# Tile 0's keys and queries in four whole-row transfers instead of eight half-row ones, and one zero product more

### Which function is being tuned?

```python
# q, k, v: (2, 8, 768, 64); n_global = 8, n_local = 96
scores = q @ k.T / 8 - slope[h] * dist         # dist: distance, or n_local for far global keys
scores = where(is_global | is_local, scores, -1e9)
a      = softmax(scores);  x = (a @ v) as (1536, 512)
h      = x @ w_in (512 x 1024);  solu = h * softmax(h)
x      = layernorm(solu) * gain @ w_out (1024 x 512)
h      = x @ moe2_w_in (512 x 2048);  out = silu(h) @ moe2_w_out (2048 x 512)
```

### What was edited?

The two halves of each unit of tile 0 become one transfer of whole rows, for keys and for queries: four transfers in place of eight. The semaphore `first_half_loaded` is gone, and both halves of the first scores wait for all of tile 0, which is again 64. In front of them stand eight zero products instead of seven.

```diff
-    first_half_loaded = sem("first_half_loaded")
...
     def load_first(eng, unit):
         rows = slice(unit * DH, unit * DH + DH)
-        for half, loaded in enumerate((first_half_loaded, early_loaded[0])):
-            keys = slice(half * 2 * KEYS, (half + 1) * 2 * KEYS)
-            queries = slice(half * 2 * P, (half + 1) * 2 * P)
-            eng.dma_start(staged_k_raw[rows, keys], k_v[0, unit][:, keys]).then_inc(loaded, 16)
-            eng.dma_start(staged_q_raw[rows, queries], q_v[0, unit][:, queries]).then_inc(loaded, 16)
+        eng.dma_start(staged_k_raw[rows, :], k_v[0, unit]).then_inc(early_loaded[0], 16)
+        eng.dma_start(staged_q_raw[rows, :], q_v[0, unit]).then_inc(early_loaded[0], 16)
...
                 keys, queries = raw_of(t, 0)
-                if t == 0 and half == 0:
-                    pe.wait_ge(first_half_loaded, 64)
-                elif t == 0 or half == 0:
+                if half == 0:
                     pe.wait_ge(early_loaded[t], 64)
...
             pe.wait_ge(zeros_made, 1)
-            keep_warm(7)
+            keep_warm(8)
             early_scores(0, 0)
             early_scores(0, 1)
```

### Where does the old version spend its time?

One profiled execution on the slowest core, in us unless ns is written; L12 is line 12 of the kernel. 1 busy time (PEld: TensorE's weight loads), 2 busy tenths in 40 slices (PEclk: granted clock), 3 DMA queues, 4 the chain that ended last, 5 costly groups with the idle time before them and its releaser, 6 DMA issues.

```text
span 489.4 us, 8015 instructions
## 1 busy us (share of the span) xinstructions
PE 480.2 (98%) x2757; PEld 412.7 (84%) x2757; DVE 302.5 (62%) x729; ACT 273.2 (56%) x607; POOL 220.5 (45%) x288
## 2 busy tenths in 40 slices
PE   8889999999999999999999999999999999999997
PEld 5557888888888888888899988988999988988995
DVE  6778755585675676666575658665565546545542
ACT  5688646576576576755854454454454454344422
POOL 6427307678678679331624431444125431444200
PEclk9999999999999999999999999999999999999999
DMA  7994103533532642402222202221016202220003
GB/s 204 252 255 119 39 3 100 159 82 80 160 100 62 160 109 54 126 0 88 87 86 88 86 5 82 86 87 50 38 64 238 86 7 80 87 86 2 0 1 129
DMA packets 20522, 44.38 MB, mean 91 GB/s; under 512 B 2624, under 2 KB 8704, under 8 KB 20480
## 3 DMA queue, kind: packets, MB, share of 16 engines
q1 hardware_dynamic: 20160, 43.47, 30.4%
q10 hardware_dynamic: 320, 0.37, 0.2%
HBM read 40.69 MB, written 3.15 MB: 90 GB/s over the span
## 4 chain that ended last, share of the span: by engine, by line
PE 94%; SPq 3%; DMA 2%; issue 0%; DVE 0%; ACT 0%
PE hidden_ps L1193 24%; PE x_ps L1028 14%; PE hidden_ps L979 11%; PE score_ps L1216 9%; PE x_t_ps L1216 5%; PE x_ps L1216 5%; PE probs_t_ps L1216 5%; PE turn_ps L1216 5%; PE x_t_ps L966 4%; PE probs_t_ps L930 4%; PE turn_ps L1009 2%; DMA staged_q_raw<-q_t 2%; PE hidden_ps L996 2%; PE score_ps L898 1%; PE score_ps L899 1%; PE score_ps L919 1%
## 5 line engine op out<-in xcount | busy, mean ns | idle before, releaser
L874 POOL TENSOR_TENSOR wo_lo<-w_raw,wo_hi 128x512 fp32r<-128x512 f32 x32 | 41.4, 1316 | 145.5 <-ACT wo_hi L1463 145.5
L1475 ACT ACTIVATE act_hi<-mix_c 128x384 fp32r<-128x384 f32 x64 | 33.7, 526 | 96.5 <-DVE mix_c L1854 96.1
L732 POOL TENSOR_SCALAR probs<-probs,exp_inv 128x232 f32<-128x232 f32 x72 | 34.7, 499 | 49.3 <-DVE exp_inv L1625 48.1
L1296 ACT ACTIVATE probs<-logits,low_logit 128x232 f32<-128x232 f32 x96 | 45.5, 477 | 2.2 <-DVE low_logit L1612 1.9
L1854 DVE TENSOR_TENSOR mix_u<-hidden_ps,mix_p 128x384 f32<-128x384 f32 x16 | 8.9, 558 | 57.0 <-PE hidden_ps L1193 57.0
L1028 PE MATMUL x_ps<-w_out_hi,u_hi 128*128 128x512 f32 x96 | 40.6, 423 | 0.0
L1859 DVE TENSOR_TENSOR act_lo<-mix_c,act_hi 128x384 fp32r<-128x384 f32 x64 | 36.1, 567 | 6.3 <-ACT mix_c L1476 5.5
L1028 PE MATMUL x_ps<-w_out_hi,u_lo 128*128 128x512 f32 x96 | 37.9, 395 | 0.0
L1028 PE MATMUL x_ps<-w_out_lo,u_hi 128*128 128x512 f32 x96 | 37.5, 391 | 0.0
L979 PE MATMUL hidden_ps<-w_in_hi,x_hi 128*128 128x512 f32 x80 | 32.9, 411 | 0.0
L1612 DVE CUSTOM_DVE_ANT_0 logits<-score_ps,bias 128x232 f32<-128x232 f32 x88 | 30.6, 395 | 3.4 <-issue 3.4
(11 more groups left out here) (215 smaller groups left out, 1444.8 us busy)
## 6 DMA issues: line engine op xcount, KB each, us to landing
w_raw<-w SPq DMA_DIRECT2D x16, 1024.0 KB, 4.9
v_sb<-v_win SPq DMA_DIRECT2D x22, 224.0 KB
late_k_raw<-k_t SPq DMA_DIRECT2D x16, 232.0 KB, 4.2
k_raw<-k_t SPq DMA_DIRECT2D x14, 232.0 KB, 3.7
out<-out_sb SPq DMA_DIRECT2D x12, 256.0 KB, 2.1
w_in_raw<-w_in SPq DMA_DIRECT2D x4, 512.0 KB, 9.7
w_out_raw<-w_out SPq DMA_DIRECT2D x4, 512.0 KB, 14.3
late_q_raw<-q_t SPq DMA_DIRECT2D x16, 128.0 KB, 3.9
```

The lines of the kernel that those rows point to most:

```text
L732: last = nc.gpsimd.tensor_scalar(probs[p][:, e, :], probs[p][:, e, :], exp_inv[:, p, e:e + 1], 0.0, ALU.mult, ALU.add)
L874: nc.gpsimd.tensor_tensor(wo_lo[j % 2][:, c, :], w2_raw[j % 2][:, c, BANK:2 * BANK], wo_hi[j % 2][:, c, :].bitcast(F32), ALU.subtract).the ...
L1296: last = nc.scalar.activation(probs[p][:, e, :], logits[b][:, e, :], ACT.Exp, scale=-1.0, bias=low_logit[:, b, e:e + 1], accum_out=exp_sum ...
L1475: nc.scalar.activation(act_hi[c][:, :], mix_c[c][:, :], ACT.Silu)
```

### How fast was the old version?

| | us |
|---|---|
| median of 3 runs | 489.7 |
| profiled execution | 491.4 |
| its span, from the first to the last event of the core | 489.4 |
| TensorE busy | 480.2 (98%) |
| VectorE, ScalarE, GpSimd busy | 302.5, 273.2, 220.5 |

### What did the forecast say?

Transfers bound the stretch up to tile 2's scores, TensorE everything behind it. First scores 0, zero product 0, landing -0.3 us took the 489.7 us median to 489.4 us, range 488.5 to 490.6.

### Did it help?

Change in run time: -0.19%.

| | before | after |
|---|---|---|
| median of 22 runs each, us | 490.11 | 489.26 |
| lowest and highest | 488.70, 491.56 | 488.62, 490.44 |
| profiled execution, us | 491.4 | 488.8 |
| its span | 489.4 | 486.8 |

The ratio is 0.9981, with a 95% interval from 0.9972 to 0.9990: 0.5 to 1.4 us faster. Two further jobs with the same kernel gave 0.9967 (0.9956 to 0.9978) and 0.9976 (0.9966 to 0.9986). The lowest times of the two kernels are alike; what went is the upper part of the spread, and with it the median. The profiled executions differ by 2.6 us: the one before is from the slower part of its kernel's spread (1.3 us over the median), the one after from the faster part (0.5 us under it).

A forecast was written before the change was run, and what follows sets the result against it.

The forecast's parts named there:

- the first rival: SP's whole 1.26 us lead reaches tile 2's landing; TensorE can use 1.14 us: 488.6 us, chance 0.17.
- What bounds it: Up to tile 2's scores transfers bound the kernel, tile 2's second query landing at 26.85; behind 27 us TensorE's own work.
- The bytes: Transfers up to tile 2's last queries: whole rows fill idle engine time from 2 to 5 us, 0 to 0.76, taken 0.3.
- The issues: Two fewer transfers on SP at the start: every later SP issue up to 1.26 us earlier; ACT gains nothing.
- the hold at 10.93: SP's 1.45 us issue of a `w_in` piece, taken as held by outstanding transfers; longer if reached sooner.
- The cap: TensorE's 1.14 us idle before tile 2's scores limits what an earlier landing is worth.
- The first scores: Tile 0 lands at 5.4 to 6.2 us, taken 5.8; scores start some 0.64 us late, costing nothing at the end.
- My fourth rival: The late first scores are not covered, ScalarE's chain losing over 3.27 us before 21.36: price 0.64, 490.3 us, chance 0.03.
- the wait of 3.27 us: ScalarE's wait for the third `w_in` piece before 21.36, said to absorb the 0.6 us delay of attention.
- The zero product: The eighth, before the first scores, ends before 5.6 us, mostly hidden behind tile 0's landing; otherwise 0.23 to 0.44 us.
- The second: Tile 2's landing stays because the lagging engine had no idle time or work just shifts queues: 489.7 us, chance 0.2.
- The third: Tile 2's landing goes back as values and `w_in` overlap earlier transfers longer: price 0.3 to 0.6, 490.2 us, chance 0.12.

The follow-up runs named there:

- experiment 2: Changed kernel, but SP waits for a step of VectorE's tables before issuing tile 1's keys, at 3.65 us: 489.64 us, ratio 0.9981.
- 10: Changed kernel, but tile 0's whole rows go in eight transfers of 32 rows instead of four of 64: 489.24 us, ratio 0.9983.
- Experiment 6: Kernel before with its eight half-row transfers, but ACT issues tile 1's two query transfers behind its own four: 490.31 us, ratio 0.9998.
- experiment 3: Kernel before with half rows, but SP issues only its unit's first half and ACT the second halves of both units: 492.69 us, ratio 1.0043.
- experiment 4: Changed kernel with 15 zero products in front of the first scores instead of 8: 489.56 us.
- experiment 5: Kernel before again, unchanged, as the second job's yardstick and for a second profile: 490.07 us.
- experiments 7 and 8: Kernel before, both halves of the first scores waiting for all of tile 0: 490.92 us, ratio 1.0010; with 11 zero products instead of 7: 490.79 us, ratio 1.0003.
- experiment 11: Changed kernel with 7 zero products instead of 8: 489.39 us against 489.24.

### Why was the prediction right or wrong?

**The number.** 489.4 was forecast and 489.26 measured, inside the range and on the side that was named. That it is so near is luck: I worked it out from a median of 489.7, which 22 runs put at 490.11, and the change is -0.85 us where I had -0.3, between the forecast and the first rival (-1.14). The two errors nearly cancel. By the criterion that I had set myself (tile 2's scores between 25.8 and 27.5 us) the mechanism was wrong: they start between 24.3 and 25.3 in all eight profiles with whole rows.

**What bounds it.** Right. TensorE sets the end behind tile 2's scores, to within 0.1 us of 462.4 in all profiles, and in both profiles of the kernel before the landing of tile 2 sets their start.

**The bytes.** This is the step that failed. I held that an engine which lags has always work and can only gain its idle time at the start, up to 0.76 us, and took 0.3. I gave the rows' length no effect beyond the first 3 us. The runs show two groups without overlap. Whole rows: share 0.92 to 1.00 from 2 to 5 us and 269 to 285 GB/s from 2 to 23 us in eight profiles. Half rows: 0.76 to 0.85 and 249 to 259 GB/s in six. In GB/s the first three microseconds nearly touch (236 to 267 against 222 to 236); the groups part behind them. Between the two profiled executions the landing moved by 3.8 us and not 0.3. These are the two ends: over all profiles tile 2's last queries land between about 23.1 and 24.7 us with whole rows, between 25.5 and 26.9 with half rows. Experiments 2 and 10 put it on the rows, 6 shows that the lead alone does not do it.

**The issues.** 1.26 us of lead was right (1.28), but I argued that the hold at 10.93 would stay or grow, since SP reached it sooner. It went away, and the issue of tile 2's last query transfer moved by about 2.7 us. That goes with the lead rather than with the rows: the last two issues of `w_in` take 0.82 us together wherever SP reaches them by 9.6 us, with half rows too (experiments 3 and 6), but 1.17 and 1.10 us in the two kernels with whole rows that reach them at 10.4 (2 and 10), and 0.83 to 1.92 us in the four with half rows that do so at 10.8 to 11.0. Experiments 6 and 2:

```profile
9.61 0.82 SPq L613 DMA_DIRECT2D w_in_raw<-w_in  x2
...
10.44 1.17 SPq L608 DMA_DIRECT2D w_in_raw<-w_in  x2
```

The lead is worth some 0.6 us on top of whole rows (experiment 2) and nothing without them (6).

**The cap.** I capped the gain at 1.14 us, the last wait alone. The 0.36 and 1.17 us ahead of it hung on `w_in` pieces, hence on the same transfers, and I had said so myself when I used them as cover. All three went, 2.67 us.

**The first scores.** The landing (6.03 for 5.4 to 6.2) and their start (6.08) came as worked out. That the delay costs nothing was wrong once the transfers were fast. The chain of the kernel after begins with it, and in experiment 4 the lowest time moved by 0.67 us for a start 0.9 us later. Between the two profiles of the kernel before a start 0.8 us later costs nothing (experiment 5). My fourth rival, given 0.03, had the right path; I asked only whether attention would lose more than 3.27 us, and not whether the wait of 3.27 us would itself go. That the lowest times of both kernels are alike (488.6 and 488.7) fits this: what a well-timed execution gains by faster transfers it pays back at the start. That is argued and not shown, since experiments 7 and 8 leave the price in the kernel before open.

**The zero product.** Hidden, as said (experiment 11).

**The other rivals.** The first (the whole lead arrives), with -1.14 us, is off by 0.3 us where the forecast is by 0.55, but the lead without the rows brought nothing (6). The second (nothing arrives) fell with the landing. The third (landing goes back) had the wrong sign: from 10 to 12 us the rate rose to 325 GB/s. The Trainium skill ("DMA: Bandwidth & Descriptors", "Issuing engines are not separate DMA queues") states that transfers of all issuing engines run on the same 16 engines, so that issuing from several at once saves only the time of the issues. Experiment 6 agrees (ratio 0.9998 with two issues moved to ACT). The rule says nothing of the rows.

### What carries over to other kernels?

When several waits in a row hang on the same stream of transfers, a faster stream takes all of them away together, and the next bound is the chain that they had covered; so ask of each cover what it waits for. Splitting a load so that its first half lands early can cost more than it brings, as here, where the split halved the rows and the stream behind it was the bound. And one profiled execution is a sample: with times that spread over 3 us, its distance to the median is as large as the effect, and a change that narrows the spread shows in the median although the best time stays.

### What was not expected of the hardware?

- Rows of 1856 and 1024 bytes in place of 3712 and 2048, in the first 720 KB alone, leave the transfers slower for some time after these have landed: 253 to 297 GB/s from 12 to 16 us in the six profiles with half rows, 300 to 331 in seven with whole ones; the eighth of these, with eight transfers, had 268 there and so shares that part with the half rows. Why it lasts so long is open.
- TensorE's clock rises at different points of the same kernel: the eight first products of the scores took 1.05 us in one execution of the changed kernel and 1.78 in another, and 1.05 and 1.92 in the kernel before, with the same work ahead of them. After an idle time of 3.26 us the granted clock was 0.50 from 10 to 12 us (experiment 3).
- The issue of a transfer of 64 rows took 0.56 to 0.61 us on SP where nothing held it, one of 32 rows 0.41 to 0.42.
- VectorE's `exp_den` of 128x4 with its wait of 0.45 to 0.47 us for ScalarE (16.08 in the kernel after) took 0.17 us in ten of the fourteen profiles, and 0.32, 0.64, 0.71 and 0.96 in the other four. In these four a GpSimd TENSOR_SCALAR of 1.04 to 1.05 us had begun before it, and it ended 0.03 us behind that one. Where only 0.08 or 0.09 us of the GpSimd instruction were left as it began (three profiles), it took its 0.17 us.
